# Attention before two expert layers: loads, fade and first steps in another order, and the exponential and its product over two banks at once

## The chip, the cores and the metric

The kernel runs on one core of a Trainium2 chip. The metric is the device time of one execution in microseconds (us). The core's engines are PE (matrix products and transposes; PEld is its loading of weights), DVE (element-wise work), ACT (functions, copies), POOL (masks, some products, indirect DMA) and SP (issues most DMAs). Each engine goes through its own list of instructions in order; an instruction that waits for a semaphore holds up everything behind it on that engine. The matrix products write to PSUM, eight banks of 512 fp32 numbers per partition.

## The reference

Three stages follow each other: a gated linear attention over 4 batches, 8 heads, 768 positions and head dimension 40; a layer that routes each of the 3072 tokens to the one of eight experts with the largest logit; and a gated feed-forward layer with an RMS norm.

```
m_new  = max(f[t] + m, i[t]);  f_s = exp(f[t] + m - m_new);  i_s = exp(i[t] - m_new)
C = f_s * C + i_s * outer(v[t], k[t]);   n = f_s * n + i_s * k[t]
y[t] = sigmoid(o[t]) * (C @ q[t]) / max(|n . q[t]|, 1)
...
e = argmax(x @ w_gate);  x = p(e) * sigmoid(x @ w_output_gate)[e] * (relu(x @ w1[e]) @ w2[e])
xn = x / rms(x) * g;     out = (silu(xn @ w_gate2) * (xn @ w_val)) @ w_out
```

## The kernel before, in words

**Attention in steps.** The sequence is cut into 6 chunks of 128 positions. One chunk of one batch is a step, so there are NT = 24 steps; step n works on chunk c = n // 4 of batch b = n % 4, all eight heads at once. Within a chunk the recurrence becomes masked matrix products; between chunks a state is carried. A chunk's gate rows (running sums and maxima of the gates) are made once at the start by scans on DVE: `first_scan` for chunk 0, `later_scan` for chunks 1 to 5, with ACT and DVE splitting them into high and low parts (`first_high`, `later_high`, `parts_low`). They go to DRAM and come back in other shapes, as key rows for four batches (`group_rows`), as query rows (`query_rows`) and, spread over partitions, as carry factors (`carry_rows`).

**A step on the engines.** PE forms the exponents (`bias`, two banks) and the scores of queries and keys (`scores`, two banks). ACT takes the exponential of the exponents, one bank at a time (`weights`, L797). DVE multiplies it with the scores, one bank at a time (`probs`, L1053). POOL masks the product in two halves (`mask`, L663) and weighs the values (`weigh`). PE transposes the output gate, after a tanh on ACT (`gates`, L805; `gate_turn`, L1510), and ACT copies it (`gate_copy`, L819). PE adds the state's part and the masked products with the values (`attend`, L1571 and L1580), then the increments of the state (L1545). For chunks after the first, POOL scales the queries by the carry (`carried`, writing `qa`, L681), ACT scales the old state (`fade`, L790), and DVE adds the increment (`update`, L1066). DVE multiplies by the gate (`gated_heads`, L1047), and PE takes heads, denominators and expert logits out of it (`head_columns`, L1556).

**Order on each engine.** The order is written out by hand. PE's iteration i holds scores(i+1), bias(i+2), at every fourth step the ranks, gate_turn(i+1), head_columns(i-1), attend(i) and increments(i). ACT's iteration i holds gate_copy(i+1), weights(i+2), gates(i+2), fade(i) and a small copy; attend(i) waits for gate_copy(i+1). DVE's iteration i finishes step i-1, does routing work of the finished chunk, and makes probs(i+1). SP issues all loads in one queue: in iteration n the query rows of step n+1, the carry rows of step n, then queries and keys, tokens (keys and values) and the output gate of step n. Once per chunk, at n % 4 == 2, it stores the next chunk's gate rows, waits until they have landed, and loads the key rows (`rows_store`, `group_rows`, L416 to L431). At the start SP loads steps 0 to 3 around the store of the first gate rows, and `query_rows(b)` of the first chunk waits for `selected(b)` on ACT, which clears the query buffer. ACT also issues eight small loads of the routing weights (`route_loads`, L808), without which head_columns(0) can't begin.

**Into the experts.** Each finished chunk (a group of 512 tokens) is routed: `choose` picks the expert, PE counts the tokens ahead of each (`ranks`), `rank_choose`, `rank_sum` and `rank_index` make the row, `gate_begin` and `gate_end` the factor. POOL then scatters the group's tokens to DRAM by expert, one indirect DMA a step (`scatter`, L691). Before the last groups are through, DVE picks two experts whose first tiles are full already (`pick_expert`, `pick_rows`), so that their weights and token tiles load early: the first tile needs groups 0 to 3 (`x_load(0)`, L467), the second group 4 as well. The weights are split into a high and a low part on ACT and DVE (`w1_low`, L1172; `w2_low`), and a token tile is transposed by PE (`x_turn`, L1607) and split by ACT and DVE (`x_low`, L1163). Then come 12 tiles of 256 tokens, 7 of 128, and the last layer in 6 tiles of 512. The matmuls of the expert layer's first product and of the last layer are issued by a helper and stand under line 1615.

Of the kernel before, what the change touches and what calls it, by code (L numbers as in the profile page):

```python
# [82 lines left out]
def build(nc, qk, tok, o_tok, ig, fg, wg, wog, w1, w2, wgv, wou, rms_g, out):  # L83
    with ExitStack() as ctx:
# [170 lines left out]
        rows_scanned = sem("rows_scanned")  # L255
        row_exp = sem("row_exp")
# [119 lines left out]
        def _(sp):  # L376
# [3 lines left out]
            def loads(n):  # L380
                c, b = divmod(n, B)
                i = b * NC + c
                if c == 0:
                    sp.wait_ge(qk_cleared, n + 1)
                else:
                    sp.wait_ge(chunk_done, n - B + 1)
                for r in range(2):
                    sp.dma_start(qk_sb[b][64 * r:64 * r + D].rearrange("p w a t -> p (w a t)"),  # L388
                                 qk[i * 2 * D + r * D:i * 2 * D + (r + 1) * D, :]).then_inc(qk_in[b], 16)
                wait(sp, update_ready, n - B + 1)  # L390
                sp.dma_start(kv_tok[b][:], tok[i * P:(i + 1) * P, :]).then_inc(tok_in[b], 16)

# [41 lines left out]
            gate_load(0)  # L434
            rows_store(0)
            group_rows(0)
            query_rows(0)
            loads(1)
            gate_load(1)
            for n in range(1, B):  # L440
                query_rows(n)
            loads(2)
            gate_load(2)
            loads(3)
            gate_load(3)
# [5 lines left out]
            for n in range(B, NT):  # L451
                if n + 1 < NT:
                    query_rows(n + 1)
                carry_rows(n)
                loads(n)
                gate_load(n)
                if n % B == 2 and n // B + 1 < NC:
                    rows_store(n // B + 1)
                    group_rows(n // B + 1)
# [302 lines left out]
        def _(act):  # L762
# [13 lines left out]

            def selected(b):
                nc.scalar.activation(bias_query[b][:], select[:].unsqueeze(2).to_broadcast([P, H, P]), ACT.Copy).then_inc(select_copied, 1)
# [14 lines left out]
            def weights(n, h):  # L793
                act.wait_ge(bias_ready, 2 * n + h + 1)
                wait(act, probs_ready, 2 * (n - 2) + h + 1)
                wait(act, wv_ready, min(n - 1, NT - B))
                nc.scalar.activation(exp_weight[n % 2][:, h].rearrange("p a t -> p (a t)"), BIAS[h], ACT.Exp).then_inc(weights_ready, 1)  # L797
# [61 lines left out]
            key_rows(0)  # L859
            first_high()  # L860
            route_loads()
            gates(0)
            selected(1)
            gate_copy(0)
            key_rows(1)
            for h in range(2):
                weights(0, h)
            later_high()
            carry_exp(1)
            gates(1)  # L870
            for h in range(2):
                weights(1, h)
            selected(2)
            selected(3)

            for i in range(NT):
                if i + 1 < NT:
                    gate_copy(i + 1)
                if i % B == 3 and i >= B:
                    gate_exp(i // B - 1)  # L880
                if i + 2 < NT:
                    weights(i + 2, 0)
                    weights(i + 2, 1)
                    gates(i + 2)
                if i + 2 < NC:
                    carry_exp(i + 2)
                if B <= i < NT - B:
                    fade(i)
                if i >= 2:
                    double_tail(i - 2)  # L890
                if i >= NT - 2:
                    w1_high(0, i - NT + 2)
# [104 lines left out]
        def _(dve):  # L997
# [51 lines left out]
            def probs(n, h):  # L1049
                dve.wait_ge(weights_ready, 2 * n + h + 1)  # L1050
                dve.wait_ge(scores_ready, 2 * n + h + 1)
                wait(dve, chunk_done, n - 1)
                dve.tensor_tensor(prob_T[n % 2][:, h].rearrange("p a t -> p (a t)"), exp_weight[n % 2][:, h].rearrange("p a t -> p (a t)"),  # L1053
                                  SCORES[h], ALU.mult).then_inc(probs_ready, 1)
# [198 lines left out]
            for h in range(2):  # L1253
                probs(0, h)
# [3 lines left out]
            for i in range(NT + 1):  # L1258
# [11 lines left out]
                if i % B == 3 and c >= 1:  # L1270
                    rank_choose(c - 1)
                    rank_sum(c - 1)
                    rank_index(c - 1)
                if i == NT - 1:
                    pick_rows(1)
                    w1_low(0, 0)
                if i == NT:
                    x_low(0, TE)
                if i + 1 < NT:
                    probs(i + 1, 0)  # L1280
                    probs(i + 1, 1)
# [508 lines left out]
```

## Time and profile before

| | us |
|---|---|
| median of 3 runs | 852.72 |
| lowest, highest | 851.76, 856.30 |
| the profiled execution | 854.48 |
| its span, from first to last instruction | 852.7 |
| PE busy | 806.8 (95%) |
| DVE, ACT, POOL busy | 517.1, 388.3, 143.5 |

The profile is of one execution, with times in us from the start of its span. The share of PE is an average over stages that differ much: attention fills about the first 170 us, the experts go on to about 445, the last layer takes the rest. PE's clock is granted at full or at half speed (2.4 or 1.2 GHz); a mean between 0.5 and 1.00 over a stretch is a mixture of the two.

### The profile page before, as it was taken

The page shows a single profiled execution, that of the slowest core. Times are in us where ns is not written, and L with a number is a line of the kernel's source. Part 1 is how long each engine was busy: PE and PEld are TensorE (multiplying, and loading weights), DVE is VectorE, ACT ScalarE, POOL GpSimd, SP SyncE. Part 2 cuts the span into 40 slices and gives each one's busy share as a digit, 9 for nine tenths or more (in the row PEclk, how much of TensorE's full clock was granted, in tenths as well). Part 3 has the DMA queues.
Part 4 walks back from the last instruction along what each step waited for, and adds up shares of the span by engine and source line. Part 5 has one row for each costly group of instructions (what it writes and reads, how often), then busy time and mean ns, then how long its engine had stood idle before and what let it go on. Part 6 is the DMA issues. An engine that isn't in the chain of part 4 may idle for free.

```text
span 852.7 us, 17718 instructions
## 1 busy us (share of the span) xinstructions
PE 806.8 (95%) x5941; PEld 731.9 (86%) x5941; DVE 517.1 (61%) x1069; ACT 388.3 (46%) x761; POOL 143.5 (17%) x209
## 2 busy tenths in 40 slices
PE   6899898788999999999989999999999999999994
PEld 3678787688999999999988898888888888888884
DVE  7468777898886877878764353354354354354331
ACT  5345544356777777787752323322323233233221
POOL 6346756430000000000000001001001001001001
PEclk8789989789999999999999999999999999999998
DMA  3766778997999899899921002001000100100000
GB/s 104 182 188 197 211 194 232 316 276 246 299 292 276 259 289 284 251 280 294 304 72 38 1 1 69 1 2 37 31 0 31 37 0 31 37 0 31 1 1 31
DMA packets 74587, 115.68 MB, mean 136 GB/s; under 512 B 10904, under 2 KB 43192, under 8 KB 74536
## 3 DMA queue, kind: packets, MB, share of 16 engines
q1 hardware_dynamic: 71128, 106.34, 42.3%
q0 software_dynamic: 2688, 8.68, 2.9%
q8 instruction: 27, 0.44, 0.2%
q14 instruction: 24, 0.20, 0.1%
q10 hardware_dynamic: 720, 0.02, 0.0%
HBM read 97.18 MB, written 17.83 MB: 135 GB/s over the span
## 4 chain that ended last, share of the span: by engine, by line
PE 72%; DMA 8%; SPq 6%; DVE 6%; issue 4%; ACT 2%; POOL 1%; DVEq 0%; POOLq 0%; ACTq 0%
PE psum L1615 41%; PE psum L1738 5%; PE psum L1737 5%; PE psum L1736 5%; PE psum L1688 3%; PE psum L1690 3%; PE psum L1689 3%; DMA gate_rows<-later_parts 3%; DMA w_raw<-w 2%; DMA og_tok<-o_tok 2%; PE psum L1556 1%; PE psum L1715 1%; PE psum L1580 1%; SPq L405 1%; SPq L388 1%
## 5 line engine op out<-in xcount | busy, mean ns | idle before, releaser
L1471 DVE TENSOR_TENSOR gated_lo<-gated,gated_hi 128x512 fp32r<-128x512 f32 x72 | 49.9, 692 | 182.2 <-ACT gated_hi L959 182.2
L954 ACT ACTIVATE sigm_sb<-psum 128x512 f32<-128x512 f32 x72 | 43.1, 598 | 249.6 <-PE psum L1615 249.6
L1615 PE MATMUL psum<-nT_hi,w_gv_hi 128*128 128x512 f32 x432 | 122.2, 391 | 1.8 <-DVE nT_lo L1458 1.8
L1615 PE MATMUL psum<-nT_lo,w_gv_hi 128*128 128x512 f32 x432 | 121.9, 390 | 0.0
L1615 PEld LDWEIGHTS psum<-nT_lo,w_gv_hi 128*128 128x128 f32 x432 | 81.1, 188 | 17.8
L1615 PEld LDWEIGHTS psum<-nT_hi,w_gv_hi 128*128 128x128 f32 x432 | 78.6, 188 | 14.4 <-issue 2.1
L1736 PE MATMUL psum<-w_out_hi,gated_hi 128*128 128x320 f32 x288 | 89.1, 309 | 0.0
L1738 PE MATMUL psum<-w_out_hi,gated_lo 128*128 128x320 f32 x288 | 89.0, 309 | 0.0
L1737 PE MATMUL psum<-w_out_lo,gated_hi 128*128 128x320 f32 x288 | 88.9, 309 | 0.0
L1615 PE MATMUL psum<-nT_hi,w_gv_lo 128*128 128x512 f32 x288 | 88.7, 389 | 0.0
L753 POOL DMA_INDIRECT out<-out_rows,slot_idx x24 | 23.1, 963 | 387.8 <-ACT out_rows L968 382.3
L1615 PE MATMUL psum<-xT_hi,first_hi 128*128 128x256 f32 (+1 forms) x456 | 78.5, 281 | 2.9 <-DVE first_hi L1179 2.6
L1688 PE MATMUL psum<-second_hi,hT_hi 128*128 128x320 f32 x248 | 78.5, 317 | 2.2 <-DVE hT_lo L1192 2.1
L1615 PE MATMUL psum<-xT_lo,first_hi 128*128 128x256 f32 (+1 forms) x456 | 78.6, 281 | 0.0
L1690 PE MATMUL psum<-second_hi,hT_lo 128*128 128x320 f32 x248 | 76.6, 309 | 0.0
L1689 PE MATMUL psum<-second_lo,hT_hi 128*128 128x320 f32 x248 | 76.5, 309 | 0.0
L849 ACT ACTIVATE second_hi<-w_raw 128x640 fp32r<-128x640 f32 x76 | 54.0, 735 | 32.2 <-PE psum L1690 29.5
L1615 PEld LDWEIGHTS psum<-xT_hi,first_hi 128*128 128x128 f32 x456 | 65.7, 193 | 3.4 <-DVE first_hi L1179 2.8
L843 ACT ACTIVATE first_hi<-w_raw 128x1536 fp32r<-128x1536 f32 x38 | 61.3, 1614 | 15.9 <-DMA w_raw<-w 15.9
L1186 DVE TENSOR_TENSOR second_lo<-w_raw,second_hi 128x640 fp32r<-128x640 f32 x76 | 59.5, 823 | 10.7 <-ACT second_hi L849 9.9
L1615 PEld LDWEIGHTS psum<-xT_lo,first_hi 128*128 128x128 f32 x456 | 65.1, 193 | 0.0
L1615 PEld LDWEIGHTS psum<-nT_hi,w_gv_lo 128*128 128x128 f32 x288 | 54.1, 188 | 11.5
(240 smaller groups left out, 1559.2 us busy)
## 6 DMA issues: line engine op xcount, KB each, us to landing
w_raw<-w SPq DMA_DIRECT2D x38, 640.0 KB, 6.4
w_raw<-w SPq DMA_DIRECT2D x38, 512.0 KB, 4.5
w_raw<-w SPq DMA_DIRECT2D x76, 128.0 KB, 4.8
kv_tok<-tok SPq DMA_DIRECT2D x24, 324.0 KB, 5.5
qk_sb<-qk SPq DMA_DIRECT2D x48, 160.0 KB
x_tile<-x_by_expert SPq DMA_DIRECT2D x12, 386.0 KB, 3.3
y_sorted<-y_tile SPq DMA_DIRECT2D x12, 323.0 KB, 5.2
og_tok<-o_tok SPq DMA_DIRECT2D x24, 160.0 KB, 5.9
```

The source lines that it names most:

```text
L843: nc.scalar.activation(first_hi[:, :, c].rearrange("p k (a q) -> p k a q", a=2), by_parity(w1_raw[:, :, c]), ACT.Copy).then_inc(w1_hi, 1)
L849: nc.scalar.activation(second_hi[:, 2 * r:2 * r + 2], w2_raw[:, 2 * r:2 * r + 2], ACT.Copy).then_inc(w2_hi, 1)
L954: nc.scalar.activation(sigm_sb[f % 2][:], bank[2 * (f % 2)][:], ACT.Sigmoid).then_inc(sig_ready, 1)
L1186: dve.tensor_tensor(second_lo[:, f], w2_raw[:, f], second_hi[:, f].bitcast(F32), ALU.subtract).then_inc(w2_lo, 1)
L1471: dve.tensor_tensor(gated_lo[f % 4][:], gated[f % 2][:], gated_hi[f % 4][:].bitcast(F32), ALU.subtract).then_inc(hv_lo, 1)
L1615: m = mm(dst, w, x, start=(n == 0), stop=(n == len(terms) - 1))
L1688: mm(o, hT_hi[:, r, c], second_hi[:, f], start=(f == 0), stop=False)
L1689: mm(o, hT_hi[:, r, c], second_lo[:, f], start=False, stop=False)
L1690: m = mm(o, hT_lo[:, r, c], second_hi[:, f], start=False, stop=(f == NF1 - 1))
L1736: mm(o, gated_hi[f % 4][:, c], w_out_hi[:, f], start=(f == 0), stop=False)
L1737: mm(o, gated_hi[f % 4][:, c], w_out_lo[:, f], start=False, stop=False)
L1738: m = mm(o, gated_lo[f % 4][:, c], w_out_hi[:, f], start=False, stop=(f == NF2 - 1))
```

## The change

SP: queries and keys, tokens and gate are now separate loads with their own waits. In the loop, iteration n issues the queries, keys and gate of step n+1, then the tokens and the carry rows of step n. The query buffer's reuse waits for the scores and `qa` that read it, no longer for all of `attend`. At the start the loads of step 1 go before the first store.

ACT: the resets of two tiles for the later scan move here from DVE (four activations with scale 0). The first steps stand in another order, `route_loads` at their end. In the loop `fade(i)` comes first, and `gates(i+2)` after `carry_exp`. The exponential is one operation over two banks, and on DVE so is the product; both count up by 2, and wait for both halves.

DVE's last steps: `pick_expert(1)` moves from the end of iteration 22 into 23; group 4's ranks and `gate_end(4)` move from iteration 23 to 24, `w1_low(0, 0)` from 23 to 24 behind `x_low(0)`, and `pick_rows(1)` from 23 to behind `gate_begin(5)`.

```diff
+            def qk_load(n):
...
                 else:
-                    sp.wait_ge(chunk_done, n - B + 1)
+                    sp.wait_ge(scores_ready, 2 * (n - B + 1))
+                    wait(sp, qa_ready, n - 2 * B + 1)
...
+            def tok_load(n):
...
+                wait(sp, chunk_done, n - B + 1)
                 wait(sp, update_ready, n - B + 1)
                 sp.dma_start(kv_tok[b][:], tok[i * P:(i + 1) * P, :]).then_inc(tok_in[b], 16)
+            def loads(n):
+                qk_load(n)
+                tok_load(n)
...
             loads(0)
             gate_load(0)
+            loads(1)
+            gate_load(1)
             rows_store(0)
             group_rows(0)
             query_rows(0)
-            loads(1)
-            gate_load(1)
-            for n in range(1, B):
+            query_rows(1)
+            for n in (2, 3):
+                loads(n)
+                gate_load(n)
                 query_rows(n)
-            loads(2)
-            gate_load(2)
-            loads(3)
-            gate_load(3)
+            qk_load(B)
+            gate_load(B)
             rows_store(1)
...
             for n in range(B, NT):
                 if n + 1 < NT:
                     query_rows(n + 1)
+                    qk_load(n + 1)
+                    gate_load(n + 1)
+                tok_load(n)
                 carry_rows(n)
-                loads(n)
-                gate_load(n)
                 if n % B == 2 and n // B + 1 < NC:
...
+            def resets():
+                nothing = ident[0:BH, 0:1].unsqueeze(2)
+                for t, value, at in ((later_keep, 1.0, 0.0), (later_drop, 0.0, NEG)):
+                    nc.scalar.activation(t[:, :, 1:P], nothing.to_broadcast([BH, NL, P - 1]), ACT.Copy, scale=0.0, bias=value).then_inc(resets_made, 1)
+                    nc.scalar.activation(t[:, :, 0:1], nothing.to_broadcast([BH, NL, 1]), ACT.Copy, scale=0.0, bias=at).then_inc(resets_made, 1)
...
-            def weights(n, h):
-                act.wait_ge(bias_ready, 2 * n + h + 1)
-                wait(act, probs_ready, 2 * (n - 2) + h + 1)
+            def weights(n):
+                act.wait_ge(bias_ready, 2 * n + 2)
+                wait(act, probs_ready, 2 * (n - 2) + 2)
...
-                nc.scalar.activation(exp_weight[n % 2][:, h].rearrange("p a t -> p (a t)"), BIAS[h], ACT.Exp).then_inc(weights_ready, 1)
+                nc.scalar.activation(exp_weight[n % 2][:].rearrange("p h a t -> p h (a t)"), psum[:, 0:2], ACT.Exp).then_inc(weights_ready, 2)
...
             key_rows(0)
+            resets()
             first_high()
-            route_loads()
+            selected(1)
             gates(0)
-            selected(1)
             gate_copy(0)
+            weights(0)
+            selected(2)
+            gates(1)
+            weights(1)
+            selected(3)
             key_rows(1)
-            for h in range(2):
-                weights(0, h)
             later_high()
             carry_exp(1)
-            gates(1)
-            for h in range(2):
-                weights(1, h)
-            selected(2)
-            selected(3)
+            route_loads()
             for i in range(NT):
+                if B <= i < NT - B:
+                    fade(i)
...
                 if i + 2 < NT:
-                    weights(i + 2, 0)
-                    weights(i + 2, 1)
-                    gates(i + 2)
+                    weights(i + 2)
                 if i + 2 < NC:
                     carry_exp(i + 2)
-                if B <= i < NT - B:
-                    fade(i)
+                if i + 2 < NT:
+                    gates(i + 2)
...
-            def probs(n, h):
-                dve.wait_ge(weights_ready, 2 * n + h + 1)
-                dve.wait_ge(scores_ready, 2 * n + h + 1)
+            def probs(n):
+                dve.wait_ge(weights_ready, 2 * n + 2)
+                dve.wait_ge(scores_ready, 2 * n + 2)
...
-            row(dve.memset(later_keep[:], 1.0))
-            row(dve.memset(later_drop[:], 0.0))
-            rsettle()
-            row(dve.memset(later_keep[:, :, 0:1], 0.0))
-            row(dve.memset(later_drop[:, :, 0:1], NEG))
-            rsettle()
+            dve.wait_ge(resets_made, 4)
             later_scan()
...
-                if i % B == 3 and c >= 1:
-                    rank_choose(c - 1)
-                    rank_sum(c - 1)
-                    rank_index(c - 1)
+                if (i % B == 3 and c >= 1 and i < NT - 1) or i == NT:
+                    rank_choose(NC - 2 if i == NT else c - 1)
+                    rank_sum(NC - 2 if i == NT else c - 1)
+                    rank_index(NC - 2 if i == NT else c - 1)
                 if i == NT - 1:
-                    pick_rows(1)
-                    w1_low(0, 0)
+                    pick_expert(1)
                 if i == NT:
                     x_low(0, TE)
+                    w1_low(0, 0)
...
-                if i % B == 3 and c >= 1:
+                if i % B == 3 and c >= 1 and i < NT - 1:
                     gate_end(c - 1)
+                if i == NT:
+                    gate_end(NC - 2)
...
-                if i == NT - 2:
-                    pick_expert(1)
             choose(NC - 1)
             gate_begin(NC - 1)
+            pick_rows(1)
             w1_low(0, 1)
```

## Rows read from the trace of the kernel before

**Rows 1.** Stretches: us, busy (x) PE, PEld, DVE, ACT, POOL; clock, DMA, GB/s.

```profile
75.50:96.40 20.90, 20.28 (x321) 17.39 (x317) 18.87 (x59) 12.33 (x39) 17.16 (x22) 1.00 0.83 235
...
148.00:171.90 23.90, 18.53 (x203) 15.18 (x199) 19.68 (x70) 8.87 (x19) 11.55 (x13) 0.79 0.99 314
...
198.00:350.00 152.00, 152.00 (x1168) 151.83 (x1169) 122.10 (x180) 112.52 (x195) 8.25 (x21) 0.99 0.93 283
```

**Rows 2.** Timeline, PE: start, us; `attend` in steps 0, 1, 2, 8, 12, 20.

```profile
22.47 1.94 PE L1580 MATMUL psum<-prob_T,kv_tok 128*41 128x128 f32 x16 [0.69 <-ACT gate L819]
...
29.77 1.08 PE L1580 MATMUL psum<-prob_T,kv_tok 128*41 128x128 f32 x16
...
34.15 1.08 PE L1580 MATMUL psum<-prob_T,kv_tok 128*41 128x128 f32 x16
...
75.52 1.07 PE L1580 MATMUL psum<-prob_T,kv_tok 128*41 128x128 f32 x16
...
96.45 1.07 PE L1580 MATMUL psum<-prob_T,kv_tok 128*41 128x128 f32 x16
...
147.97 1.07 PE L1580 MATMUL psum<-prob_T,kv_tok 128*41 128x128 f32 x16
```

**Rows 3.** Timeline: work that waited for a load; in brackets idle time and releaser.

```profile
38.20 1.33 PE L1532 MATMUL psum<-qk_sb 40*128 40x128 f32 x16 [2.67 <-DMA qk_sb<-qk]
...
105.58 0.47 ACT L805 ACTIVATE og_pad<-og_tok 128x320 f32<-128x320 f32 x1 [3.96 <-DMA og_tok<-o_tok]
```

**Rows 4.** Waits of SP's queue, 0 to 200 us: total, times, longest.

```profile
SPq L430 <- DMA gate_rows<-later_parts: 26.6, 5, 7.8
```

**Rows 5.** Timeline of the first 20 us, SP's queue and ACT.

```profile
8.06 0.67 SPq L430 DMA_DIRECT2D bias_key<-gate_rows  x2
...
8.75 0.47 ACT L805 ACTIVATE og_pad<-og_tok 128x320 f32<-128x320 f32 x1 [3.03 <-issue]
...
11.07 1.07 ACT L797 ACTIVATE exp_weight<-psum 128x512 f32<-128x512 f32 x2
...
14.10 0.74 ACT L770 ACTIVATE later_parts<-later_g 32x640 fp32r<-32x640 f32 x1 [1.95 <-DVE later_mu L1033]
...
16.98 1.98 ACT L778 ACTIVATE bias_query<-select 128x1024 fp32r<-128x1024 f32 x2
```

**Rows 6.** DMA issues of the first 22 us: count, KB, median us to landing.

```profile
og_tok<-o_tok SPq DMA_DIRECT2D x4, 160.0 KB, 4.1
...
gate_rows<-first_parts SPq DMA_DIRECT2D x1, 64.0 KB, 1.7
```

**Rows 7.** Timeline of a clean step: the product on DVE, masks on POOL.

```profile
79.44 1.28 DVE L1053 TENSOR_TENSOR prob_T<-exp_weight,psum 128x512 f32<-128x512 f32 x2
...
80.21 1.22 POOL L663 TENSOR_SCALAR_AFFINE_SELECT prob_T<-prob_T 128x512 f32<-128x512 f32 x2 [0.70 <-DVE prob_T L1053]
```

**Rows 8.** Timeline from the last attention step to the second expert tile.

```profile
163.17 1.23 DVE L1176 TENSOR_TENSOR first_lo<-w_raw,first_hi 128x1024 fp32r<-128x1024 f32 x1
...
164.43 0.69 DVE L1179 TENSOR_TENSOR first_hi<-w_raw,first_hi 64x512 fp32r<-64x512 f32 x1
...
168.64 1.01 POOL L691 DMA_INDIRECT x_by_expert<-y_tok,x_row  x1 [8.68 <-DVE y_tok L1141]
...
170.81 0.69 DVE L1167 TENSOR_TENSOR xT_lo<-psum,xT_hi 128x512 fp32r<-128x512 f32 x1 [2.54 <-ACT xT_hi L836]
...
172.49 0.96 POOL L691 DMA_INDIRECT x_by_expert<-y_tok,x_row  x1 [0.30 <-issue]
...
180.36 0.40 SPq L467 DMA_DIRECT2D x_tile<-x_by_expert  x1
...
183.75 0.85 PE L1607 MATMUL psum<-ident,x_tile 128*128 128x128 f32 x6 [2.19 <-DMA x_tile<-x_by_expert]
...
187.27 0.69 DVE L1167 TENSOR_TENSOR xT_lo<-psum,xT_hi 128x512 fp32r<-128x512 f32 x1
...
197.95 0.61 PE L1615 MATMUL psum<-xT_hi,first_hi 128*128 128x256 f32 x3 [2.58 <-DVE first_hi L1179]
```

More of the change, by code:

```diff
@@ L255, in build @@
         rows_scanned = sem("rows_scanned")
+        resets_made = sem("resets_made")
         row_exp = sem("row_exp")
@@ L378, in _ @@
             sp.dma_start(row_f[:].rearrange("r c t -> r (c t)"), fg).then_inc(rows_in, 16)
-            def loads(n):
+            def qk_load(n):
                 c, b = divmod(n, B)
@@ L389, in loads @@
                                  qk[i * 2 * D + r * D:i * 2 * D + (r + 1) * D, :]).then_inc(qk_in[b], 16)
+            def tok_load(n):
+                c, b = divmod(n, B)
+                i = b * NC + c
+                wait(sp, chunk_done, n - B + 1)
                 wait(sp, update_ready, n - B + 1)
                 sp.dma_start(kv_tok[b][:], tok[i * P:(i + 1) * P, :]).then_inc(tok_in[b], 16)
+            def loads(n):
+                qk_load(n)
+                tok_load(n)
             def gate_load(n):
@@ L1047, in gated_heads @@
                 dve.tensor_tensor(zT[n % 2][q].rearrange("p (r j) t -> p r (j t)", r=2), OUT_T[q], gate[n % 2][q], ALU.mult).then_inc(z_ready, 1)
-            def probs(n, h):
-                dve.wait_ge(weights_ready, 2 * n + h + 1)
-                dve.wait_ge(scores_ready, 2 * n + h + 1)
+            def probs(n):
+                dve.wait_ge(weights_ready, 2 * n + 2)
+                dve.wait_ge(scores_ready, 2 * n + 2)
                 wait(dve, chunk_done, n - 1)
-                dve.tensor_tensor(prob_T[n % 2][:, h].rearrange("p a t -> p (a t)"), exp_weight[n % 2][:, h].rearrange("p a t -> p (a t)"),
-                                  SCORES[h], ALU.mult).then_inc(probs_ready, 1)
+                dve.tensor_tensor(prob_T[n % 2][:].rearrange("p h a t -> p h (a t)"), exp_weight[n % 2][:].rearrange("p h a t -> p h (a t)"),
+                                  psum[:, 2:4], ALU.mult).then_inc(probs_ready, 2)
             def update(n):
@@ L1252, in _ @@
             rsettle()
-            for h in range(2):
-                probs(0, h)
+            probs(0)
             parts_low(4, later_g[:], later_mu[:], *(later_parts[:, n] for n in range(4)))
@@ L1269, in _ @@
                     gate_begin(c - 1)
-                if i % B == 3 and c >= 1:
-                    rank_choose(c - 1)
-                    rank_sum(c - 1)
-                    rank_index(c - 1)
+                if (i % B == 3 and c >= 1 and i < NT - 1) or i == NT:
+                    rank_choose(NC - 2 if i == NT else c - 1)
+                    rank_sum(NC - 2 if i == NT else c - 1)
+                    rank_index(NC - 2 if i == NT else c - 1)
                 if i == NT - 1:
-                    pick_rows(1)
-                    w1_low(0, 0)
+                    pick_expert(1)
                 if i == NT:
                     x_low(0, TE)
+                    w1_low(0, 0)
                 if i + 1 < NT:
-                    probs(i + 1, 0)
-                    probs(i + 1, 1)
+                    probs(i + 1)
                 if i % B == 2 and c >= 1:
```

## The prediction

> **What bounds the kernel now.** I read the profile in this order: the table of stretches, the starts of the attention steps in the timeline, the idle time noted beside stalled instructions, the waits of SP's queue, and the timeline of the start and the end of attention.
>
> The table shows where time can be won at all [rows 1]. From 198 to 350 us PE is busy for all 152.00 us, so what is won or lost before 198 us reaches the end of the kernel one for one. Attention is different. In the undisturbed stretch PE is busy 20.28 of 20.90 us with the clock at 1.00 and DMA at 0.83. At the end of attention DMA stands at 0.99, PE is busy for 18.53 of 23.90 us, and the clock is granted at 0.79.
>
> The starts of the steps tell how much of attention is stall [rows 2]. I take the first product of `attend` as the mark, A(n). Steps 8 to 12 run from 75.52 to 96.45, 20.93 us for four, or 5.23 a step. Steps 8 to 20 run from 75.52 to 147.97, 72.45 us for twelve; at the pace of the clean four they would take 3 x 20.93 = 62.79. Steps 0 to 8 take 75.52 - 22.47 = 53.05, or 6.63 a step. So more than 9 us of stall lie on either side of step 8.
>
> The idle time says what the stalls are [rows 3]. PE waits 2.67 us for the query and key load of step 4, and ACT waits 3.96 us for an output gate; there are three such waits for gates after step 4, at steps 5, 13 and 17. While ACT waits there, `fade` stands behind it, the state behind `fade`, and PE behind the state. Those loads are late since SP issues in order: once a chunk it stores the gate rows and stands until they have landed, 26.6 us in five waits, up to 7.8 [rows 4], and the next step's loads stand behind that.
>
> **The change part by part.**
>
> *Loads a step ahead, fade first.* In the loop SP now issues the queries, keys and gate of step n+1 in iteration n, before the store and its wait. Their new waits (scores and `qa` of step n-3, tanh of step n-3) are over by then. Counted from A(n-4), at which the token load of n is released, they go out about one step before the store, some five steps (25 us) before use; the longest wait of [rows 4] is 7.8. The carry rows now stand behind 0.8 MB of loads in their iteration; they are wanted by `qa` about 8 us after issue, and in the step after a store about 4, against the store's own mean landing of 26.6 / 5 = 5.3 [rows 4]. If POOL's `qa` waits 1 us there, PE does not see it, for it uses `qa` more than a step later. `fade` before `gate_copy` falls into ACT's wait for PE's transpose. I cost both at nothing, and take all twelve steps from 8 on at the clean pace: 72.45 - 62.79 = **9.7 us gained**. DMA was at 0.83 in the clean stretch [rows 1], and all of attention must now run like that; it fits, with little to spare.
>
> *The start.* Here the change first costs. The loads of step 1 now go ahead of the first gate rows. A gate load of the first 22 us lands 4.1 us after its issue, and the first store landed in 1.7 [rows 6] on an empty queue. The loads of step 1 are issued by about 4.9 us (eight issues at about 0.4), so they occupy the queue until about 9; the store, ready at about 6.5, lands at about 10.3 instead of 8.06 [rows 5]. The first exponential moves from 11.07 to about 13.3. Bounds of this: 0 if the store is not held up, 4.1 if all of the loads land first; I take 2.2.
>
> From there ACT is the chain. Before, it went from 11.07 to 18.96 (16.98 + 1.98) with 1.95 us idle for the scan [rows 5]: 5.94 us of work. The scan now starts earlier (four memsets leave DVE; their four activations, two of them like the 0.74 us one of [rows 5], fall into ACT's wait for the first scan), so the idle time goes. `key_rows(1)` comes in, a copy half as wide as the 0.99 us ones of [rows 5], 0.5. And the eight routing loads, which ACT issues for some 3.03 us [rows 5], move from a place where ACT had nothing else to do to just before `gate_copy(1)`, for which `attend(0)` waits. So 13.3 + 5.9 + 0.5 + 3.0 = 22.7, one more copy of 0.6 and the handover: A(0) at about 23.5 instead of 22.47, **1.0 lost**. If no store is held up it is 1.2 us earlier than before; if all bounds go the wrong way, 3 later. Also queued behind: `parts_low(4)` on DVE waits for ACT's `later_high`, and `probs(1)` stands behind it, at about 22; PE's `scores(2)` wants it after `attend(0)`, so it hides.
>
> The Trainium skill, "DMA: Bandwidth & Descriptors", section "Anatomy of one DMA — SWDGE (gpsimd) path", gives a DMA a fixed cost of about 2.0 us plus its bytes at 436 GB/s. By that the first store would land about 2.2 us after issue, nothing would be late, and the sum would be 2.2 us better; the 1.7 on the empty queue agrees, the mean of 5.3 in the loop does not, so I go by the queue.
>
> After A(0): the first step at a cold clock 7.30 as before, two steps at 34.15 - 29.77 = 4.38 [rows 2], and five at the clean 5.23: A(8) = 23.5 + 7.3 + 8.8 + 26.2 = 65.8 instead of 75.52, **9.7 gained**, the loss at the start already in it. The 2.67 us for step 4's load go since SP no longer stands for `selected(2)` before loads 2 and 3.
>
> *One operation over both banks.* No row shows an operation 1024 wide from two banks. The pair on DVE takes 1.28, the pair on ACT 1.07 [rows 5, 7]. Merged, each lies between nothing saved and 0.1 saved; I take 0.05, and neither engine sets the pace. The price is the first half's head start: POOL's two masks (1.22, [rows 7]) began 0.7 after the product began, and can now begin only at its end, 0.5 later. POOL had 0.70 us idle just before them, so this hides; uncovered it would cost up to 0.5 in each of the 16 scatter steps, 8 us. I take 0.
>
> *The last steps.* This is the part that loses. `pick_expert(1)`, the ranks and gates of group 4, `pick_rows(1)` and `w1_low(0,0)` move later on DVE, mostly behind `x_low(0)`. That frees steps 22 and 23, but what PE then waits for is the first expert tile. Call the start of `x_low(0)` X (170.81, [rows 8]); it hangs on the scatter of group 3, which keeps its place. So X moves with attention and no further; DMA's backlog of 0.99 may start a little earlier, which I leave out (0 to 2 us).
>
> Behind X, DVE does `x_low` (1.0), `w1_low(0,0)` (163.17 to 165.12, 1.95), then what stood between 165.12 and the first scatter of group 4 at 168.64, 3.5: first scatter at X+6.5 instead of X-2.2. The four keep their spacing (168.64 to 172.49, 3.85): last at X+10.3. The second tile's load followed the last scatter by 180.36 - 172.49 = 7.87 under full queues; now 5.0 to 7.9, so X+15.3 to X+18.2. PE's transpose followed by 3.39 (183.75), ACT's copies by about 2 (between 0 and the 3.5 to 187.27, where DVE was busy): `x_low(1)` at X+20.7 to 23.6 instead of X+16.5. From there DVE's chain to the second tile's matmuls is unchanged, 197.95 - 187.27 = 10.68. PE thus resumes at X+31.4 to X+34.3 instead of X+27.1: **4.3 to 7.2 lost, I take 5.5**. Nothing hides it: PE is full from there on [rows 1].
>
> **The sum**: -9.7 (start to step 8) - 9.7 (steps 8 to 20) + 5.5 (tail) = -13.9. The profiled execution took 854.48 us (span 852.7 and 1.8 around it), so 840.6; the median of the runs is 852.72, so I predict **839 us**.
>
> **The rivals.**
> 1. *The tail is free.* If the second tile's load lands as soon as before, or another chain hides it: 852.7 - 19.4 = 833. For it: DMA's queue is shorter by then. Against it: POOL's scatters need DVE's gates, which stand in order behind `x_low(0)`. 0.13.
> 2. *DMA keeps half the stalls.* Loads go out earlier but bytes bind: 0.83 in the clean stretch is an average, and the store's landing reached 7.8. Half of 19.4 stays: 852.7 - 9.7 + 5.5 = 848.5. 0.20.
> 3. *POOL becomes the pace.* Masks 0.5 later in 16 steps: 839 + 8 = 847. For it: 0.70 us idle is thin. Against it: the masks are wanted most of a step later. 0.07.
> 4. *Slower.* The late scatter of group 4 decides alone: its 5.5 us stay, the start costs 1 to 2, and the stalls only change place (a carry row late instead of a gate). 852.7 + 5.5 + 1.5 = 860. It decides once the stalls give back less than 7 of their 19. 0.05.
> 5. *Forecast*, 834.5 to 843.5: 0.55.
>
> **How the numbers follow.** About 0.5% (4.3 us) is what a measurement here tells from no change, so faster means below 848.5: all of the forecast and of rival 1, half of rival 2, most of rival 3, 0.84. Within: the rest of these and a little of rival 4, 0.11; slower 0.05. The range reaches into rivals 1 and 2: 832 to 848.
>
> **What would show it.** A(0) near 23.5; A(8) near 66; steps 8 to 20 in 63 us with no idle time for gates or queries; PE's second tile resuming some 32.5 us after `x_low(0)`, the first scatter of group 4 about 6.5 after it. Wrong would be: waits for `carry` or masks on PE, a step above 5.3 in the loop, or the second tile's matmuls no further from X than 28.

## The result, and the profile after

The changed kernel takes 849.45 us, the median of its runs, against 855.6 for the kernel before on the same chips; the ratio is 0.9925, with a 95% interval of 0.9906 to 0.9943. That is faster by 0.75%, about 6.4 us. I had forecast 13.9 us off and 839 us, with a range that ended at 848. The sign was right and the size was not, by some 7.5 us. (The 839 was counted from 852.72, the median of three runs of the kernel before; over 20 runs it is 855.6, so 2.9 of the 10.4 us between 839 and 849.45 belong to the base.) The profiled execution took 849.38 us (span 847.6), 5.10 less than the one of before.

The first view after is the timeline of PE, reduced to `attend` (start, duration) in steps 0, 8, 9, 10, 11, 12 and 20:

```profile
22.35 1.94 PE L1592 MATMUL psum<-prob_T,kv_tok 128*41 128x128 f32 x16 [0.69 <-ACT gate L838]
...
64.15 1.08 PE L1592 MATMUL psum<-prob_T,kv_tok 128*41 128x128 f32 x16 [0.41 <-POOL prob_T L676]
...
69.79 1.07 PE L1592 MATMUL psum<-prob_T,kv_tok 128*41 128x128 f32 x16 [0.61 <-POOL prob_T L676]
...
79.55 1.94 PE L1592 MATMUL psum<-prob_T,kv_tok 128*41 128x128 f32 x16
...
88.17 1.07 PE L1592 MATMUL psum<-prob_T,kv_tok 128*41 128x128 f32 x16
...
93.95 1.07 PE L1592 MATMUL psum<-prob_T,kv_tok 128*41 128x128 f32 x16
...
137.90 1.08 PE L1592 MATMUL psum<-prob_T,kv_tok 128*41 128x128 f32 x16
```

Against [rows 2] the gain at each mark of the prediction is this; each line is a difference of two starts:

| mark | before | after | gain | forecast |
|---|---|---|---|---|
| A(0) | 22.47 | 22.35 | 0.1 | -1.0 |
| A(8) | 75.52 | 64.15 | 11.4 | 9.7 |
| A(20) | 147.97 | 137.90 | 10.1 | 19.4 |
| X, start of `x_low(0)` | 170.81 | 163.03 | 7.8 | 19.4 |
| PE resumes, second tile | 197.95 | 193.19 | 4.8 | 13.9 |

So the start won more than I thought, and then steps 8 to 20 took 73.75 us where I had 62.8 and the kernel before 72.45. The miss is in that line: the 9.7 us of stall that were to go are still there, and 1.3 more. The other marks nearly cancel (1.7 better at the start, 2.5 better behind X, 2.3 worse between A(20) and X). The stalls are not where they were. Before, ACT waited for gates [rows 3], and steps 13 and 17 took 10.1 and 8.1 us; now two steps in a row, 9 and 10, take 9.8 and 8.6 us.

The stretches say what these two steps are (columns as in [rows 1]):

```profile
64.10:88.20 24.10, 21.34 (x241) 18.08 (x241) 16.78 (x40) 10.41 (x30) 17.65 (x21) 0.72 0.80 224
88.20:137.90 49.70, 46.03 (x717) 39.11 (x713) 44.56 (x130) 24.96 (x71) 33.37 (x40) 1.00 0.79 211
137.90:170.00 32.10, 20.23 (x223) 17.50 (x220) 21.47 (x76) 9.73 (x21) 11.51 (x14) 0.79 0.96 285
```

In the first stretch PE is counted as busy for 21.34 of 24.10 us, yet it does only three steps, 8 to 10, which take 15.7 at the clean pace. The mean granted clock is 0.72, a mixture of full and half speed: `attend` of step 10 lasts 1.94 us instead of 1.07. What PE did before it fell is in the timeline of all engines at step 9:

```profile
68.42 1.23 POOL L676 TENSOR_SCALAR_AFFINE_SELECT prob_T<-prob_T 128x512 f32<-128x512 f32 x2
...
68.50 3.11 DVE L1138 TENSOR_TENSOR seen<-seen,seen_now 128x8 bf16<-128x8 bf16 x1
...
69.60 0.75 POOL L686 TENSOR_TENSOR v_weighted<-kv_tok,exp_weight 128x328 f32<-128x328 f32 x1
...
70.32 1.26 POOL L694 TENSOR_TENSOR qa<-qk_sb,carry 104x512 f32<-104x512 f32 x1
...
71.54 1.21 DVE L1071 TENSOR_TENSOR prob_T<-exp_weight,psum 128x1024 f32<-128x1024 f32 x1
...
72.89 1.26 PE L1544 MATMUL psum<-qk_sb 40*128 40x128 f32 x16 [1.72 <-DVE prob_T L1071]
```

A sum over 8 numbers a partition takes DVE 3.11 us. It begins just after the first of POOL's two masks (68.42) and ends (71.61) with POOL's `qa` (71.58); the product of step 10 stands behind it, PE waits 1.72 us for that product, and its clock falls. POOL runs masks, weights and `qa` back to back since it is late. Its waits from 40 to 150 us show that:

```profile
POOL qa L694 <- issue: 24.8, 12, 5.3
POOL prob_T L676 <- DVE prob_T L1071: 2.6, 2, 1.3
```

POOL stands in front of `qa`, 12 times and up to 5.3 us, and hardly ever waits for the product any more: the masks are late because `qa`, which stands before them in POOL's list, was late. The profile names no releaser for these waits (`issue`). But `qa` reads the carry rows, and ACT's `fade`, which reads them too, was held by their DMA until 55.79, 0.10 us before `qa` began after its longest wait:

```profile
55.79 0.99 ACT L809 ACTIVATE faded<-state,carry 104x41 f32<-104x41 f32 x4 [2.01 <-DMA carry<-gate_rows]
...
55.89 1.28 POOL L694 TENSOR_TENSOR qa<-qk_sb,carry 104x512 f32<-104x512 f32 x1 [5.32 <-issue]
```

SP, whose queue brings the carry rows, still stands behind each row store, longer than before (26.6 in five, up to 7.8, in [rows 4]):

```profile
SPq L441 <- DMA gate_rows<-later_parts: 33.3, 5, 8.9
```

```profile
63.23 0.33 SPq L431 DMA_DIRECT2D gate_rows<-later_parts  x1
69.42 0.62 SPq L441 DMA_DIRECT2D bias_key<-gate_rows  x2
70.09 0.24 SPq L424 DMA_DIRECT2D bias_query<-gate_rows  x1
70.43 0.67 SPq L390 DMA_DIRECT2D qk_sb<-qk  x2
71.15 0.35 SPq L408 DMA_DIRECT2D og_tok<-o_tok  x1
71.60 0.38 SPq L398 DMA_DIRECT2D kv_tok<-tok  x1
72.07 1.18 SPq L416 DMA_DIRECT2D carry<-gate_rows  x2
```

In this timeline of SP's queue nothing goes out from 63.6 to 69.4, and then all rows and loads of the next steps in a burst, the carry rows last.

At the end of attention the rows that answer to [rows 8] are:

```profile
163.03 0.69 DVE L1185 TENSOR_TENSOR xT_lo<-psum,xT_hi 128x512 fp32r<-128x512 f32 x1 [8.97 <-ACT xT_hi L855]
...
169.43 1.01 POOL L704 DMA_INDIRECT x_by_expert<-y_tok,x_row  x1 [18.99 <-DVE y_tok L1159]
...
173.34 1.27 POOL L704 DMA_INDIRECT x_by_expert<-y_tok,x_row  x1 [0.30 <-issue]
...
176.60 0.40 SPq L480 DMA_DIRECT2D x_tile<-x_by_expert  x1
...
182.52 0.69 DVE L1185 TENSOR_TENSOR xT_lo<-psum,xT_hi 128x512 fp32r<-128x512 f32 x1
...
193.19 0.62 PE L1627 MATMUL psum<-xT_hi,first_hi 128*128 128x256 f32 x3 [0.18 <-DVE first_hi L1197]
```

### The profile page after: what moved, and what is told of

The parts are those of the page before. It is cut to its first block, busy times and chain, and to the rows that moved or that the text cites. A ratio compares the mean times of both kernels' runs of the same rounds, so it can differ in the third digit from the quotient of the medians.

```text
span 847.6 us, 17707 instructions
## 1 busy us (share of the span) xinstructions
PE 801.3 (95%) x5941; PEld 727.1 (86%) x5941; DVE 517.8 (61%) x1041; ACT 387.3 (46%) x741; POOL 142.0 (17%) x209
## 4 chain that ended last, share of the span: by engine, by line
PE 75%; DMA 8%; DVE 6%; SPq 4%; issue 3%; ACT 2%; POOL 1%; DVEq 0%; ACTq 0%; POOLq 0%
PE psum L1627 43%; PE psum L1750 5%; PE psum L1749 5%; PE psum L1748 5%; PE psum L1700 3%; PE psum L1702 3%; PE psum L1701 3%; DMA carry<-gate_rows 2%; DMA w_raw<-w 2%; PE psum L1544 2%; PE psum L1592 1%; DMA gate_rows<-later_parts 1%; PE psum L1568 1%; PE psum L1727 1%; PE psum L1619 1%
```

## The experiments

Theory at first: the carry rows, now last in SP's iteration, cost steps 8 to 20 what the early loads bring. Rivals: full DMA engines, so that a stall only changes place; POOL's masks, late through the merged product. The kernels were run in four lots, each with runs of the kernel before on the same chip; since that kernel's median lay between 852.95 and 855.9 in them, compare ratios. The step times are from one profiled execution each; A(8) differs by up to 5 us between kernels with the same start (e7, e8, e10), most of it from a stop of PE in step 7 that the last section shows, so only the twelve steps are read closely. For e13 no step times are given.

| kernel | median us | ratio to before, interval | A(8) | steps 8 to 20 |
|---|---|---|---|---|
| changed | 849.45 | 0.9925, 0.9906 to 0.9943 | 64.15 | 73.75 |
| e1 carry rows first | 850.49 | 0.9934, 0.9909 to 0.9959 | 63.47 | 71.56 |
| e2 operations split | 847.87 | 0.9906, 0.9876 to 0.9936 | 65.13 | 71.64 |
| e3 old last steps | 848.20 | 0.9907, 0.9872 to 0.9943 | 65.46 | 71.71 |
| e5 fade late | 849.30 | 0.9918, 0.9890 to 0.9945 | 65.28 | 71.23 |
| e7 row store early | 841.62 | 0.9825, 0.9788 to 0.9862 | 67.23 | 64.16 |
| e8 e7 and e1 | 839.11 | 0.9808, 0.9770 to 0.9847 | 62.50 | 64.17 |
| e9 before, store early | 843.51 | 0.9846, 0.9808 to 0.9884 | 70.70 | 64.61 |
| e11 choice late | 849.53 | 0.9933, 0.9903 to 0.9963 | 67.02 | 77.80 |
| e10 e8, split | 838.81 | 0.9836, 0.9785 to 0.9886 | 67.43 | 63.82 |
| e13 e8, old last steps | 835.26 | 0.9783, 0.9749 to 0.9817 | | |
| e14 e8, old start | 843.95 | 0.9882, 0.9843 to 0.9920 | 69.05 | 64.17 |
| e15 e8, old loads | 840.49 | 0.9855, 0.9823 to 0.9888 | 66.67 | 64.16 |
| e16 stand a step earlier | 847.83 | 0.9915, 0.9888 to 0.9942 | 62.66 | 74.01 |
| e17 e16 and e1 | 847.87 | 0.9919, 0.9890 to 0.9948 | 67.18 | 70.50 |
| e4 short stand, carry first | 838.94 | 0.9789, 0.9746 to 0.9832 | 64.38 | 64.44 |

**e1: the carry rows first.**

```diff
             for n in range(B, NT):
+                carry_rows(n)
                 if n + 1 < NT:
...
                 tok_load(n)
-                carry_rows(n)
```

> The changed kernel with the carry rows of n issued first in SP's iteration again, ahead of the loads of n+1. Theory (the carry rows behind the early loads cost steps 8 to 20 what those loads bring): POOL's waits for carry and ACT's fade waits go, steps 8 to 20 fall from 73.75 us to 63 to 68, and the time from 849.4 to 839 to 844. Rival one (the DMA engines are full, a stall only changes place): the carry rows are early but qk, gate or tok rows late, steps 8 to 20 stay at 72 to 75, the time within 2 us of 849.4. Rival two (the merged operation makes POOL's masks late): PE still waits 0.3 to 0.6 us for prob_T in most steps, the time 847 to 850.

The theory fell: no gain in time, and steps 8 to 20 are 2.2 us shorter at most. POOL's idle time before `qa` shrinks from 24.8 to 9.8 us (with the waits put down to the carry rows, from 25.9 to 12.7), and PE waits for query rows instead, in six places, of which the second line is one. In the first line it waits 1.39 us for what is likely the key rows, which went out at 69.05:

```profile
73.06 0.70 PE L1535 MATMUL psum<-bias_query,bias_key 128*128 128x512 f32 x2 [1.39 <-issue]
...
102.94 0.73 PE L1535 MATMUL psum<-bias_query,bias_key 128*128 128x512 f32 x2 [0.75 <-DMA bias_query<-gate_rows]
```

These rows stand behind the store like the carry rows. The stall changed place, as rival one had it; whether for lack of DMA or because SP stands, this run can't say.

**e2: the operations split again.** `weights(n)` and `probs(n)` loop over the two banks with counts of 1, as before the change.

> The changed kernel with the exponential and the product made bank by bank, as before. Theory (the merged operation is worth nothing either way): ACT and DVE have some 0.05 us more per step, steps 8 to 20 stay within 1.5 us of 73.75, the time 848 to 851. Rival (the merged product takes POOL's first mask its head start of some 0.6 us per step, and POOL sets the pace): PE's waits for prob_T go, steps 8 to 20 at 68 to 71, the time 844 to 847.

Steps 8 to 20 got 2.1 us shorter, more than the theory allowed and less than the rival wanted. In e1, e3 and e5 they got 2.0 to 2.5 us shorter as well, so the 73.75 of the changed kernel's one trace may be on the high side. The ratio's interval holds that of the changed kernel. It decides nothing; e10 does.

**e3: the last steps in their old places** (ranks and `gate_end(4)` in iteration 23, `pick_rows(1)` and `w1_low(0, 0)` ahead of the product of step 24, `pick_expert(1)` in 22).

> The changed kernel with VectorE's last steps (ranks, gates and picks of the last groups, first split of w1) in their old places. Theory (the new places cost the tail some 3 us after the first expert's x, and free 3.5 us in steps 20 to 23 that x does not use): w1_low(1,1) at X+27 instead of X+30, steps 20 to 23 at 16 to 17 us instead of 13.5, X itself 0 to 3 us later, the time 846 to 849. Rival (the freed steps carry X along): X 3.5 us later, the time 849 to 851.

Steps 20 to 23 took 16.5 us as expected, and X came at 162.47 all the same: nothing of what the change frees there reaches X. `w1_low(1, 1)`, which lets PE go on, ended 29.1 us after X, not 27; in the changed kernel 30.1. The time is not told apart from the changed kernel's.

**e5: fade late.** `fade(i)` goes behind `carry_exp`, last as before, and `gates(i+2)` goes back ahead of `carry_exp`.

> The changed kernel with the fade at its old place, last of the loads' users in ACT's iteration, all else as changed. Theory (both users of carry wait, POOL's qa most): ACT's 3.3 us of waits for carry leave the head of its iteration, POOL's stay, the time 846 to 849. Rival (the fade first is the whole loss, as it holds gate copy, exponential and tanh of its iteration): steps 8 to 20 at 63 to 66 us, the time 839 to 842.

ACT's waits for carry went, and POOL stood 26.4 us before `qa` as the theory had it. The rival fell; the place of `fade` is worth nothing that can be measured.

Theory S then, which the next runs try: none of the rows alone, but the stand of SP behind the row store, which makes all of them late.

**e7: the row store issued early**, so that the wait in `group_rows` finds it landed.

```diff
+                if n == B:
+                    rows_store(2)
                 if n % B == 2 and n // B + 1 < NC:
-                    rows_store(n // B + 1)
                     group_rows(n // B + 1)
+                    if n // B + 2 < NC:
+                        rows_store(n // B + 2)
```

> The changed kernel with each group's row store issued four steps before SP needs it, right after the key rows of the group before, so that SP does not stand 7 to 9 us behind it; all else as changed. Theory S (that stand, three times in steps 6 to 20, makes carry, key, qk and query rows late and eats the early loads' lead): steps 8 to 20 fall from 73.75 us to 66 to 69, the time from 849.4 to 842 to 845. Rival P (POOL needs some 4.6 us busy of a clean step of 4.96 from the first scatter on and can't catch up once it is late, and VectorE's small operations wait out POOL's chains): steps 8 to 20 stay at 70 to 74, the time 846 to 850.

Steps 8 to 20 fall by 9.6 us, to 64.16, and the ratio from 0.9925 to 0.9825, intervals apart: 1.0%, or 8.6 us. Both are a little better than theory S gave. The same bytes move; only SP no longer stands. In the twelve steps DMA is busier than before and not idler: these are the stretches of the kernel before, the changed kernel, e7 and e8 (columns as in [rows 1]; the share of DMA is the last but one).

```profile
75.50:148.00 72.50, 65.72 (x958) 55.91 (x955) 57.82 (x182) 36.74 (x115) 49.78 (x60) 0.93 0.77 216
64.15:137.90 73.75, 67.37 (x952) 57.16 (x952) 61.29 (x168) 35.36 (x99) 50.97 (x61) 0.91 0.79 215
67.20:131.40 64.20, 60.88 (x958) 52.15 (x954) 59.98 (x170) 34.14 (x98) 47.36 (x57) 1.00 0.83 234
62.50:126.70 64.20, 60.86 (x958) 52.12 (x954) 59.98 (x170) 34.40 (x99) 48.36 (x59) 1.00 0.91 248
```

So neither full DMA engines nor POOL's pace set the time of these steps.

**e8: both.** The diffs of e1 and e7.

> The row store issued early, as in the kernel before this one, and the carry rows first in SP's iteration. Theory S with the carry rows: no load is late any more, steps 8 to 20 at 63 to 67 us, the time 838 to 843. Rival P: POOL's masks are still late by 0.3 to 0.6 us a step and the stall at steps 9 to 11 stays, steps 8 to 20 at 69 to 72, the time 845 to 849.

The twelve steps are as in e7, the time within what S gave; that it is below e7 is within the intervals. Its POOL waits from 40 to 150 us are those of a kernel in step: the masks wait for the product, and what stood before `qa` is gone:

```profile
POOL prob_T L679 <- DVE prob_T L1074: 20.1, 15, 2.6
...
POOL qa L697 <- DMA carry<-gate_rows: 0.2, 1, 0.2
```

**e9: the kernel before, with the same edit as e7 alone.**

> The kernel before, with nothing but the row store issued early. Theory S (the stand behind the row store is what the stalls of the kernel before come from): steps 8 to 20 fall from 72.45 us to 66 to 68, the time from 854 or 855 to 848 to 850. Rival (the loads themselves were issued too late, whatever SP waits for): steps 8 to 20 at 70 to 72.5, the time 852 to 855.

More than expected: 1.5%, twice what the whole change under study brings, and steps 8 to 20 at 64.61. So the stalls of the kernel before came from the stand too, and loads issued in their own step are early enough without it.

**e11: the choice of experts late**, `choose(c - 1)` behind `head_sum(i - 1)`.

> The changed kernel with VectorE's choice of experts of a group (7 small operations, in one of which it stood 3.1 us while POOL ran masks, weights and qa) moved behind the step's product and normalisation. Theory L (that stand delays the product of step 10, TensorE waits 1.7 us for it, its granted clock then falls to 0.5 for two steps): steps 9 to 11 take 11 to 13 us instead of 18.4, steps 8 to 20 67 to 69, the time 842 to 845. Rival P (POOL is behind anyway, the stand only shows it): the stand comes at another operation or the mask is late instead, steps 9 to 11 at 16 to 19 us, the time 847 to 850.

Theory L fell. Steps 9 and 10 still took 8.8 and 6.4 us, and later ones got longer. The 3.11 us of DVE are how lateness shows, not where it comes from.

The next four undo one part of the change each in e8, where the stand no longer hides what a part is worth.

**e10: e8 with the operations split.**

> The changed kernel with early row store and early carry rows (e8, 839.1 us), and the exponential and the product made bank by bank as before. Theory (the merged operation is worth nothing): within 1.5 us of 839.1, steps 8 to 20 at 63.5 to 65. Rival (masks start 0.5 us late in each step and POOL is nearly full, so the split is better): steps 8 to 20 at 62 to 63, 835.5 to 837.5.

The theory holds: no difference (0.9836 and 0.9808, intervals overlap), twelve steps at 63.82.

**e13: e8 with the old last steps.**

> e8 (839.1 us) with VectorE's last steps in their old places. Theory (the new places cost some 3 us behind the first expert's x, and what they free in steps 20 to 23 x does not use): 836 to 838, second tile's matmuls 27 us after x_low(0) instead of 30. Rival (the freed steps carry x along once the loads are in time): x_low(0) 3 us later, 839 to 841.

The median is just below what the theory gave, and the lowest of all; beside e8 it is 0.25% on the ratio, with intervals that overlap, so the 2 us are likely and not shown. Against the changed kernel the intervals are far apart (0.9783 and 0.9925): this version beats both kernels.

**e14: e8 with the old start** of SP, ACT and DVE.

> e8 (839.1 us) with the start of SP, ACT and VectorE as in the kernel before. Theory (the start is where the change wins: attend of step 8 comes at 62.5 us in e8 and at 70.7 in the kernel before with an early store): attend of step 8 at 69 to 71, the time 845 to 848. Rival (what the start wins is given back at the end of attention, where DMA is full): 840 to 843.

The ratio goes from 0.9808 to 0.9882, some 6.4 us, with A(8) at 69.05 as the theory had it; the time lies between the two expectations. The two intervals just touch (0.9843 and 0.9847), so the time alone does not settle it. The trace helps: ahead of the step that varies, A(7) is 62.44 in e14 and 55.88 to 57.23 in e7, e8 and e10. The start is the part of the change that wins, by 5 us or more in the traces.

**e15: e8 with the old loads** (`loads(n)` and `gate_load(n)` in iteration n, and none for step 4 ahead of the second store).

> e8 (839.1 us) with queries, keys and gate of step n issued in iteration n again, not a step ahead. Theory S (the loads were only late since SP stood behind the row store, so a step of lead is worth nothing once it does not stand): 838 to 841, steps 8 to 20 at 64 to 65.5. Rival (the lead itself is worth several us): gates late by 1 us or more in every other step, steps 8 to 20 at 67 to 70, 842 to 846.

The twelve steps are the same to 0.01 us: a step of lead is worth nothing there once SP doesn't stand. The median lies where S had it; the ratio is 0.47% above e8's, and the intervals overlap. What there is of a difference lies in steps 2 and 3, 6.6 and 6.8 us each against 4.4 and 5.0 in e8.

Open was which of the rows behind the stand carries the loss.

**e16: store, wait and key rows a step earlier** (`n % B == 1`), the stand as long as it was.

> The changed kernel with the row store, the wait for it and the key rows one step earlier in SP's loop (n % 4 == 1); the stand is as long as before. Theory K (the key rows of a new chunk come too late for its first exponents): steps 8 to 20 fall from 73.75 us to 66 to 69, the time 842 to 846. Rival A (the stand makes all that is behind it late, wherever it lies): steps 8 to 20 at 71 to 75, the time 847 to 851.

**e17: e16 with the carry rows first.**

> The same with the carry rows first in SP's iteration. Theory K with the carry rows (both are late, and either alone is enough to hold PE): steps 8 to 20 at 64 to 67, the time 840 to 844. Rival A: steps 8 to 20 at 70 to 74, the time 846 to 850.

Both came out as rival A: 74.01 and 70.50 us, no gain in time. The stand costs at either place. Which rows carry the loss these runs don't separate: all of them still stood behind the store, and query and token loads were not moved alone.

**e4: a short stand**: the carry rows first, the store at `n % B == 1`, wait and key rows at `n % B == 2`.

> The changed kernel with the carry rows first, the row store at n % 4 == 1 and the wait for it with the key rows at n % 4 == 2, so that SP stands for what is left of the landing, some 2 to 4 us instead of 7 to 9. If the length of the stand decides (rival A): half of e7's and e8's gain or more, steps 8 to 20 at 65 to 68, the time 840 to 844. Theory K: the key rows come as late as in the changed kernel or a little earlier, steps 8 to 20 at 68 to 72, the time 844 to 848.

Its stands, over the same 200 us:

```profile
SPq L441 <- DMA gate_rows<-later_parts: 20.5, 5, 6.1
```

The mean is 4.1 us, against 33.3 / 5 = 6.7 in the changed kernel, and all of the loss is gone: 64.44 us, 0.9789, better than either expectation. So there is no fixed price per us of stand. Nor does length alone decide. By the gaps in SP's timeline, the four stands in the loop are 6.2, 3.1, 4.3 and 4.7 us here, and no step from 8 to 20 takes more than 6.4. In the changed kernel they are 9.0, 5.9, 8.1 and 7.7: the one of 5.9 is followed by the steps of 9.8 and 8.6, the one of 8.1 by steps of 5.8 and 5.0. The kernel before stalled in steps 13 and 17 after stands of 4.7 and 5.3. With the loads and the carry rows ahead, stands of 3 to 5 us were covered; where the limit lies is not shown.

## Why the prediction was wrong

**"Loads a step ahead, fade first", 9.7 us: the step that failed.** I saw the cause [rows 4] and took it that early loads put it out of reach: "some five steps (25 us) before use; the longest wait of [rows 4] is 7.8". Three things were wrong in that. The stand itself stayed, and grew from 26.6 / 5 = 5.3 to 6.7 us a time; I had used its old length. Why it grew was not tried; over steps 8 to 20 the share of DMA hardly moved, from 0.77 to 0.79. The lead was less than I said. The queries and keys of step 11 went out at 59.64, and its scores are due about 1 us after A(9) = 69.79: 11 us, two steps. Those of step 12, the first behind the stand, went out at 70.43 and are due one step of 5.23 later, at 76: 6 us. I had five steps. And only two of the six kinds of loads got a step of lead (queries with keys, and gates); tokens, key and query rows did not, and the carry rows fell behind. "I cost both at nothing" for these rows was wrong in its reason, since POOL did wait 24.8 us, and moving them alone (e1) gained nothing in the time, since the stand stayed. e7 sizes the step: the twelve steps give back 9.6 us once the stand is gone, which is the 9.7 of the forecast, by an edit that the change doesn't have; that the two agree is luck in part, since they are counted from different stalls. By ratios, that 8.6 us more than covers the 7.5 that I was off.

**"The start", 9.7 us gained: right, and better than forecast.** The first gate rows are late as I had it: the store landed and the key rows went out at 10.53 (forecast about 10.3, before 8.06 in [rows 5]). The first exponential began at 14.12, not 13.3. What I mis-sized is the 3.0 us of routing loads on ACT's path. ACT issues them from its queue while its compute goes on:

```profile
17.46 0.94 ACTq L832 DMA_DIRECT2D head_out<-wg  x2
...
18.21 1.05 ACT L797 ACTIVATE bias_query<-select 128x1024 fp32r<-128x1024 f32 x1
...
18.42 0.77 ACTq L832 DMA_DIRECT2D head_out<-wog  x2
...
19.15 0.62 ACT L800 ACTIVATE bias_key<-key_tail 128x512 fp32r<-128x512 f32 x1
```

All eight were issued between 17.46 and 20.8 us, while ACT went from one activation to the next, so they cost little; the 3.03 us of idle time in [rows 5] was not their price here. A(0) came at 22.35 instead of 23.5, step 0 took 6.1 us instead of 7.3, and A(8) came 1.7 us ahead of the forecast, though PE waited 0.3 and 0.4 us for masks in steps 7 and 8.

The Trainium skill, "DMA: Bandwidth & Descriptors", section "Anatomy of one DMA — SWDGE (gpsimd) path", gives its fit for DMAs of the gpsimd path; carried over to this store of SP's, as the prediction did, it is an estimate of 2.2 us from issue to landing. The trace has it issued at 6.10, with SP waiting for it until 10.53, which is 4.4. Behind one step's loads it took 4.4, on the empty queue 1.7 [rows 6], so going by the queue was right.

**"One operation over both banks", 0: right.** The merged exponential takes 1.02 us and the merged product 1.22, against 1.07 and 1.28 for the pairs [rows 5, 7], the 0.05 that I took. e10 finds no price for the masks' later start.

**"The last steps", 5.5 us lost: right in mechanism, too large.** The first scatter of group 4 came at X+6.4 (forecast X+6.5), the last at X+10.3 (X+10.3). The second tile's load then went out at X+13.6, not X+15.3 to 18.2. That is the term I mis-sized: the load followed the last scatter by 3.3 us, where I took 5.0 to 7.9 from the full queues of before. The 3.3 to PE's transpose and the 10.7 from `x_low(1)` to the matmuls were as forecast. PE resumed at X+30.2 instead of X+31.4 to 34.3, so 3.0 lost instead of 5.5. "X moves with attention" was wrong the other way: it gained 7.8 where A(20) gained 10.1 and A(23) 13.6 (151.40 after 164.95), for it hangs on the scatter of group 3 and then on a load for which PE waits until 5.6 us after its issue (154.96 to 160.57), with DMA at 0.96.

Rival 2, half of the stalls kept, came nearest (848.5), by a mechanism that e7 refutes: it was the order of one queue, not bytes. Rival 4 had named what the trace then showed, "the stalls only change place (a carry row late instead of a gate)", but held it for slower in total, at 0.05.

## What to carry to other kernels

A wait in the middle of a queue that issues all loads is a cost of its own: issue the store early and wait for it late before moving the loads around it. A lead counts from when its buffers come free, less every stand of the queue, and must cover the rows that were not moved as well. Where one late operand sets off waits on three engines, moving any one of them only shows the next.

## What the runs showed of the hardware

A short wait of PE can cost several times its length. In the changed kernel PE waited 1.72 us from 71.2 on. The granted clock, 1.00 until then, fell to 0.50, the lower of its two levels (1.2 GHz), and `attend` of step 10 took 1.94 us; that of step 11, at 88.17, took 1.07 again. Steps 9 and 10 took 18.4 us where two at 5.23 take 10.5.

```profile
69.80:72.90 3.10, 1.38 (x34) 1.29 (x34) 3.07 (x4) 2.40 (x7) 2.86 (x4) 1.00 0.42 126
76.00:84.00 8.00, 8.00 (x77) 6.98 (x76) 4.30 (x13) 2.88 (x8) 4.43 (x6) 0.50 1.00 247
```

DVE's small operations can wait out POOL's chains. The sum of 128x8 numbers took 3.11 us beside POOL's masks, weights and `qa`, and 0.17 us in e1, where POOL ran an indirect DMA at that time; in e1 it was another of the seven operations, 2.32 us, that ended with POOL's `qa`. The Trainium skill, "SBUF — State Buffer", section "SBUF: two separate sides", says that DVE with two inputs in SBUF and GpSimd reading SBUF share a pair of ports as an exclusive lock, held for the whole instruction. The trace agrees that DVE is blocked outright, and here it is blocked for four of POOL's instructions in a row (two masks, the weights, `qa`), not one.

In e7, PE stopped in the middle of the 16 products of one `attend`, with no semaphore event to release it, and the step took 10.1 us:

```profile
57.09 0.52 PE L1595 MATMUL psum<-prob_T,kv_tok 128*41 128x128 f32 x5
...
59.52 1.29 PE L1595 MATMUL psum<-prob_T,kv_tok 128*41 128x128 f32 x10 [1.90 <-issue]
```

The same stop stands in step 7 of e2, e3, e8, e9, e10, e13, e14 and e15, from 0.26 us (e9) to 1.90 (e7 and e10). With 1.90 the step took 10.1 and 10.2 us, with 1.35 in e8 it took 6.6; that is 3.5 of the 4.7 us between A(8) in e7 (67.23) and e8 (62.50). It goes with a packet of some 16 KB on a queue that the profile calls `instruction`. In e7 this packet falls between 56.5 and 57.0 us:

```profile
q8 instruction: 1, 0.02, 15.2%
```

In all nine traces PE goes on 2 to 3 us after such a packet; in the eight without the stop it falls at least 3.4 us before A(7). So PE likely stood for its own instructions. No run tried it, and why the packet is late is open.
